# Two token tiles of one expert share a first product of 256 columns in three rounded products

### What does this kernel compute?

```python
logits = x @ w_gate + modality_bias[modality_id]      # layer 2: no bias
e_idx = np.argmax(logits, axis=1)
gate_w = softmax(logits)[np.arange(N), e_idx]
for e in range(E):                                    # E=8, D=384, F=1024
    mask = e_idx == e                                 # layer 2: the first 384 of them
    h = np.maximum(x[mask] @ w1[e], 0.0)
    out[mask] = gate_w[mask, None] * (h @ w2[e])
```

### What was edited?

A plan made on VectorE marks in each tile's code whether it and the next one are of the same expert (`PAIRED`) and whether w1's parts have to be made for it (`FRESH`). Pairs begin at odd tiles in layer 0 and at even ones in layer 1, not before tile 3. In a pair the first product has 256 columns, of both tiles; w1 and x are split in high and low parts in float32r, and three products are summed. Its result comes in four quarters instead of two halves. Tiles that have no partner are done as before. The parts of w1 and x for a pair are made by ScalarE and VectorE in the tile or pair before it. GpSimd gathers two tiles, then scatters two. The warming products behind the plan go from 18 to 10. The core of the diff:

```diff
-    ..., WARM_PLAN, WARM_FIRST = ..., 18, 4
+    ..., WARM_PLAN, WARM_FIRST = ..., 10, 4
+    FQ = FC // 4
+    ALIGN = (1, 0)
+    SPLIT, PAIRED, FRESH, NUMBER = 1, 2, 4, 3
+        w1_hi = sb("w1_hi", [P, DC, F], F32R)
+        w1_lo = sb("w1_lo", [P, DC, F], F32R)
-        xT = sb("xT", [P, DC, T])
+        xT = sb("xT", [P, DC, 2 * T])
+        xT_hi = sb("xT_hi", [P, DC, 2 * T], F32R)
+        xT_lo = sb("xT_lo", [P, DC, 2 * T], F32R)
...
         def all_tiles(...):
+            def two(j):
+                what = ...
+                with eng.If((what & PAIRED) < 1):
+                    single(layer, j, a, what)
+                    with eng.If(j + 1 < count):
+                        one(j + 1, 1 - a)
+                with eng.If((what & PAIRED) > 0):
+                    pair(layer, j, a, what)
...
 # GpSimd, for each two tiles
+                def two(j):
+                    gather(layer, j + 2, a)
+                    gather(layer, j + 3, 1 - a)
+                    scatter_behind(j - 1, 1 - a)
+                    with pool.If(j + 1 < count):
+                        scatter_behind(j, a)
...
 # ScalarE
+            def pair(layer, j, par, what):
+                next_code = load_code(act, layer, j + 2)
+                for q in range(4):
+                    act.wait_ge(h_made[layer], 2 * j + q + 1)
+                    sa.activation(h_hi[:, q * FQ:(q + 1) * FQ, :], p_hq[q % 2][:, :, :], ACT.Relu).then_inc(h_high[layer], 1)
...
+                with act.If((next_code & PAIRED) > 0):
+                    turn_x_high(layer, j + 2, 0)
+                    pieces_of(next_code, range(DC))
+                    scaled_rows(layer, j, par, 0)
...
 # VectorE, plan
+                ts(inside[:, :], iota_p[:, 1:NX + 1], ends[:, E:E + 1], None, ALU.is_lt)
-                stt(code[layer][:, :], enum[:, :], 2.0, split[:, :], ALU.mult, ALU.add)
+                nv.memset(inside[:, 0:3], 0.0)
+                ch.do(nv.memset(inside[:, NX - 1:NX], 0.0))
+                ch.do(stt(paired[...], enew[:, 1:NX], 0.0, inside[...], ALU.is_equal, ALU.mult))
+                ch.do(stt(again[...], enew[...], 0.0, paired[:, 0:NX - 3], ALU.is_equal, ALU.mult))
+                stt(bits1[...], paired[...], float(PAIRED), split[...], ALU.mult, ALU.add)
+                ch.do(stt(fresh[...], again[...], 0.0, paired[...], ALU.is_equal, ALU.mult))
+                ch.do(stt(bits2[...], fresh[...], float(FRESH), bits1[...], ALU.mult, ALU.add))
+                stt(code[layer][...], enum[...], float(1 << NUMBER), bits2[...], ALU.mult, ALU.add)
 # VectorE, tiles
+            def pair(layer, j, par, what):
+                next_code = load_code(dve, layer, j + 2)
+                for q in range(4):
+                    if layer == 0 and q < 2:
+                        row_logits(j - 1, 1 - par, q)
+                    dve.wait_ge(h_high[layer], 2 * j + q + 1)
+                    at = slice(q * FQ, (q + 1) * FQ)
+                    stt(h_lo[:, at, :], p_hq[q % 2][:, :, :], 0.0, h_hi[:, at, :].bitcast(F32),
+                        ALU.max, ALU.subtract).then_inc(h_ready[layer], 1)
+                with dve.If((next_code & PAIRED) > 0):
+                    xT_low(layer, j + 2, 0)
+                    w1_low(next_code, range(DC))
+                    xT_low(layer, j + 3, 1)
+                if layer == 0:
+                    for half in range(2):
+                        row_logits(j, par, half)
+                with dve.If((what & SPLIT) > 0):
+                    by_place(dve, what, split_low)
...
 # TensorE
+            def pair(layer, j, par, what):
...
+                pe.wait_ge(xT_split, seen + 2)
+                pe.wait_ge(w1_ready, DC * n)
+                for q in range(4):
+                    wait_pos(pe, h_ready[layer], 2 * j - 1 + q)
+                    for f in range(FQ):
+                        col = (q * FQ + f) * P
+                        for c in range(DC):
+                            for m, (lhs, rhs) in enumerate(((w1_hi, xT_hi), (w1_hi, xT_lo), (w1_lo, xT_hi))):
+                                last = mm(p_hq[q % 2][:, f, :], lhs[:, c, col:col + P], rhs[:, c, :],
+                                          start=(c == 0 and m == 0), stop=(c == DC - 1 and m == 2))
+                    last.then_inc(h_made[layer], 1)
+                turn_x(layer, j + 2, par)
+                pe.reg_mov(code_next, load_code(pe, layer, j + 2))
+                pe.wait_ge(w2_ready, NPC * (g + 1))
+                product(layer, j, 0, g, 4)
+                turn_x(layer, j + 3, 1 - par)
+                product(layer, j + 1, 1, g, 4)
```

More of the change, by code:

```diff
@@ L211, in chain_program @@
         esplit = sb("esplit", [P, NX])
+        inside = sb("inside", [P, NX])
+        paired = sb("paired", [P, NX])
+        again = sb("again", [P, NX])
+        fresh = sb("fresh", [P, NX])
+        bits1 = sb("bits1", [P, NX])
+        bits2 = sb("bits2", [P, NX])
         enum = sb("enum", [P, NX])
@@ L265, in chain_program @@
         lgr_ps = p_sm[:, 256:256 + E]
+        p_x2 = [p_xt, p_sm]
+        p_o2 = [p_o, p_rk]
+        p_hq = [t[:, :, :].rearrange("p f t -> p (f t)").rearrange("p (f t) -> p f t", t=2 * T) for t in p_h]
         rank_ps = p_rk[:, 0:NT * E].rearrange("p (c e) -> p c e", e=E)
@@ L375, in by_place @@
         def by_place(eng, what, split):
-            g = eng.snap((what >> 1) + 1, min_val=1, max_val=2 * E)
+            g = eng.snap((what >> NUMBER) + 1, min_val=1, max_val=2 * E)
             for place in range(2):
@@ L396, in all_tiles @@
                 before()
-            tile(layer, 0, 0, what)
+            single(layer, 0, 0, what)
             count = eng.snap(last + 1, min_val=1, max_val=NSLOT)
             with eng.If(count > 1):
[L400 to L405, removed]
+                if a:
+                    two(1)
+                else:
+                    one(1, 1)
+            with eng.Fori(1, (NSLOT + 1 - a) // 2) as i:
+                with eng.If(2 * i + a < count):
+                    two(2 * i + a)
             return last
@@ L623, in scatter, with send_and_fetch, scatter_behind, rows_fetched @@
                                       oob_is_err=False).then_inc(rows_sent[layer], 16)
[L625 to L635, removed]
+            def send_and_fetch(layer):
+                pool.wait_ge(plan_known, layer + 1)
+                a = ALIGN[layer]
+                last = pool.value_load(last_tile[layer][0:1, 0:1], min_val=0, max_val=NSLOT - 1)
+                count = pool.snap(last + 1, min_val=1, max_val=NSLOT)
+                def scatter_behind(j, par):
+                    wait_pos(pool, dst_copied[layer], 3 * j)
+                    wait_pos(pool, rows_sent[layer], 16 * j)
+                    scatter(layer, j, par)
+                gather(layer, 2, 0)
+                if not a:
+                    gather(layer, 3, 1)
+                pool.wait_ge(gates_known, layer + 1)
+                pool.wait_ge(out_zeroed if layer else x2_zeroed, 16)
+                def two(j):
[4 more added lines that the diff above has]
+                        scatter_behind(j, a)
+                with pool.If(count > 1):
+                    if a:
+                        two(1)
+                    else:
+                        scatter_behind(0, 0)
+                with pool.Fori(1, (NSLOT + 1 - a) // 2) as i:
+                    with pool.If(2 * i + a < count):
+                        two(2 * i + a)
+                return last
+            def rows_fetched(layer, last):
+                odd = (last >> 1) + 2 if not ALIGN[layer] else ((last + 1) >> 1) + 1
+                even = (last >> 1) + 2 if not ALIGN[layer] else ((last + 1) >> 1) + 2
+                for par, n in enumerate((even, odd)):
+                    pool.wait_ge(x_gathered[par][layer], 16 * n)
             def last_rows(layer, last):
@@ L662, in _ @@
                 gather(0, par, par)
-            last = all_tiles(pool, 0, tile)
+            last = send_and_fetch(0)
             last_rows(0, last)
             pool.wait_ge(rows_sent[0], 16 * (last + 1))
-            for par in range(2):
-                pool.wait_ge(x_gathered[par][0], 16 * ((last + 4 - par) >> 1))
+            rows_fetched(0, last)
             mark(layer_mark, layer_marked)
@@ L673, in _ @@
                 gather(1, par, par)
-            last = all_tiles(pool, 1, tile)
+            last = send_and_fetch(1)
             last_rows(1, last)
             pool.wait_ge(rows_sent[1], 16 * (last + 1))
-            for par in range(2):
-                pool.wait_ge(x_gathered[par][1], 16 * ((last + 4 - par) >> 1))
+            rows_fetched(1, last)
         @block.scalar
@@ L769, in exponentials, with turn_x, turn_x_high, w1_piece @@
                 sa.activation(ex[:, :, :], dif[:, :, :], ACT.Exp).then_inc(exp_done, 1)
-            def turn_x(layer, j):
+            def turn_x(layer, j, half):
                 act.wait_ge(x_turned[layer], j + 1)
```

(176 more changed lines are left out.)

28 lines of the change are left out of this document (20 added, 8 removed).

### What does the profiler show before the change?

The page is one execution under the profiler, slowest core; times in us unless marked ns, Lnnn a source line. Parts: engine busy times, 40 slices in busy tenths (PEclk is TensorE's granted clock), DMA queues, the critical chain, the costliest instruction groups (busy, mean ns, idle before and its releaser), DMA issues.

```text
span 379.8 us, 10390 instructions
## 1 busy us (share of the span) xinstructions
PE 355.1 (93%) x3278; PEld 345.3 (91%) x3279; DVE 209.2 (55%) x559; ACT 136.8 (36%) x285; POOL 165.0 (43%) x291
## 2 busy tenths in 40 slices
PE   7599999989999999999999998799999999999990
PEld 6499998879999999999999997689999999999990
DVE  4767776688888555555555584865114555155110
ACT  4446667505443222221122252015225455255210
POOL 4878885152565222333333361525334433344311
PEclk9989999989999999999999999899999999999997
DMA  7977991469998111111111501089279996591100
GB/s 246 416 269 238 396 356 45 143 163 393 386 396 311 42 42 42 42 42 42 42 42 42 208 18 34 9 264 322 65 233 347 339 342 220 212 346 44 31 21 17
DMA packets 31473, 68.41 MB, mean 180 GB/s; under 512 B 5525, under 2 KB 21188, under 8 KB 31312
## 3 DMA queue, kind: packets, MB, share of 16 engines
q1 hardware_dynamic: 27696, 57.76, 42.4%
q0 software_dynamic: 3744, 10.23, 8.4%
HBM read 59.15 MB, written 10.14 MB: 182 GB/s over the span
## 4 chain that ended last, share of the span: by engine, by line
PE 80%; DMA 6%; issue 4%; POOL 4%; DVE 1%; ACT 1%; SPq 1%; POOLq 0%; ACTq 0%; DVEq 0%
PE p_h L1260 37%; PE p_o L1282 29%; DMA w_sb<-in_moe_w 3%; PE p_sc L1169 3%; PE p_xt L1237 2%; PE p_y L1154 2%; PE p_y L1141 2%; DMA nat<-in_rkv 2%; POOL row_id L372 2%; PE p_o L1091 1%; PE p_tab L1130 1%; PE p_x L1130 1%; PE p_kv L1120 1%; DMA xg<-x_rows,src_idx 1%; POOL sc L561 1%
## 5 line engine op out<-in xcount | busy, mean ns | idle before, releaser
L1260 PE MATMUL p_h<-xT,w_sb 128*128 128x128 f32 x1296 | 149.4, 275 | 1.7 <-ACT xT L683 1.0
L1260 PEld LDWEIGHTS p_h<-xT,w_sb 128*128 128x128 f32 x1296 | 148.4, 192 | 2.4 <-issue 1.3
L1023 DVE SCALAR_TENSOR_TENSOR h_lo<-p_h,h_hi 128x512 fp32r<-128x512 f32 x54 | 37.3, 691 | 75.1 <-ACT h_hi L785 74.0
L1040 DVE CUSTOM_DVE_ANT_0 lg_prod<-y_row,wg_all 128x384 f32<-128x384 f32 x112 | 55.7, 552 | 41.2 <-ACT y_row L795 41.1
L1282 PE MATMUL p_o<-w_hi,h_hi 128*128 x216 | 74.9, 347 | 0.0
L785 ACT ACTIVATE h_hi<-p_h 128x512 fp32r<-128x512 f32 x54 | 32.3, 599 | 112.3 <-PE p_h L1260 112.3
L1282 PE MATMUL p_o<-w_lo,h_hi 128*128 x216 | 72.7, 336 | 0.0
L1282 PE MATMUL p_o<-w_hi,h_lo 128*128 x216 | 72.7, 336 | 0.0
L593 POOL TENSOR_TENSOR dst_mark<-zeros 128x1 f32<-128x1 f32 x54 | 15.4, 285 | 105.2 <-DVE y_row L1040 65.7
L871 DVE TENSOR_TENSOR w_lo<-w_raw,w_hi 128x1024 fp32r<-128x1024 f32 x36 | 41.9, 1220 | 7.5 <-ACT w_hi L683 7.5
L1282 PEld LDWEIGHTS p_o<-w_lo,h_hi 128*128 128x128 f32 x216 | 40.7, 188 | 0.0
(11 more groups left out here) (183 smaller groups left out, 386.8 us busy)
## 6 DMA issues: line engine op xcount, KB each, us to landing
w_raw<-in_moe_w SPq DMA_DIRECT2D x12, 1536.0 KB, 9.5
w_sb<-in_moe_w SPq DMA_DIRECT2D x12, 1536.0 KB, 9.2
nat<-in_rkv SPq DMA_DIRECT2D x11, 576.0 KB, 9.4
krT<-in_kr_by_dim SPq DMA_DIRECT2D x12, 512.0 KB, 8.0
x_rows<-x_rows SPq DMA_DIRECT2D x12, 192.0 KB, 2.1
out<-zeros SPq DMA_DIRECT2D x1, 2304.0 KB, 16.4
wg_all<-in_moe_w_gate_by_expert SPq DMA_DIRECT2D x1, 1536.0 KB, 7.9
xg<-x_rows,src_now POOLq DMA_INDIRECT x27, 4.6
```

Source lines behind the costliest of these rows:

```text
L1023: stt(h_lo[:, at, :], p_h[n][:, :, :], 0.0, h_hi[:, at, :].bitcast(F32), ALU.max, ALU.subtract).then_inc(h_ready[layer], 1)
L1040: last = nv.tensor_tensor_reduce(out=lg_prod[:, n, :], in0=y_row[par][:, 0:DM], in1=wg2_all[:, e, :], op0=ALU.mult, op1=ALU.add, scale=1.0 ...
L1260: last = mm(p_h[half][:, f, :], w1_sb[place][:, c, col:col + P], xT[:, c, :], start=(c == 0), stop=(c == DC - 1))
```

### What were the times without the change?

| what | value |
|---|---|
| median of three runs | 382.9 us |
| the profiled execution: its time, its span | 381.5 us, 379.8 us |
| TensorE busy | 355.1 us (93% of the span) |
| VectorE, GpSimd, ScalarE busy | 209.2, 165.0, 136.8 us |
| granted TensorE clock, mean over the span | 0.979 |
| chain that ended last, share of TensorE | 80% (first product 37%, second 29%) |
| layer 0, tiles 0 to 14; layer 1, tiles 0 to 11 | about 85 to 234 us; 251 to 370 us |

### Did it help?

Run time went up by 4.3%.

The change made the kernel slower: 396.9 us (median of 4 runs, 396.6 to 402.0) against 382.6 us in the same session, a ratio of 1.0426 (95% interval 1.038 to 1.047); the two medians alone stand 1.037 apart, one of the four runs having taken 402.0 us. The profiled execution took 396.6 us, its span 394.8 us, against 381.5 and 379.8 us before.

A forecast was written before the change was run, and what follows sets the result against it. TensorE was taken to set the pace in both expert layers. From 382.9 us, about 18 us saved by seven or eight pairs and 4 us of cost added back gave 369 us, range 363.5 to 376.5.

The forecast's parts named there:

- A pair's first product takes 8.0 to 8.7 us, 8.35 likely: TensorE, expert layers: 72 products of 256 columns replace two tiles' 10.72 us of first products, saving 2.4 us per pair.
- Seven or eight pairs: Six pairs from tiles 3 to 14 of layer 0, 6 with 7 and perhaps 10 with 11 in layer 1; about 18 us.
- The pairs in layer 0 give back 0.3 us each, by the gathers: Layer 0: VectorE's splits delay the scatter and the next pair's gather behind it; 0.3 us for each of six pairs.
- Fresh starts cost 0.6 us each: Where a fresh pair begins, VectorE splits w1 and x beside the logits; 0.6 us for each of three or four starts.
- The plan's five more steps and eight fewer warming products come out even: In the plan: five more steps on VectorE against eight fewer warming products, no net change in time.
- The strongest way to the other side: Pairs' first products: 256 columns cost no less than 384, 12.5 us, 1.8 us lost per pair; kernel 400 us; slower given 0.08.
- as long as no other engine becomes the later one: Both expert layers: TensorE sets the pace, 9.86 us per tile without gap; under this condition its savings shorten the kernel.
- 18 us of saving: Both expert layers: seven or eight pairs, each saving 2.4 us of first products on TensorE, about 18 us.
- 4 us of cost: Expert layers: allowance of 0.3 us for each of six pairs and 0.6 us for each of three or four fresh starts.

### Why was the prediction wrong?

**The main cause.** The forecast was 369 us; the kernel took 396.9 us, 14.3 us more than before. What made it slower is not the new products but the program around them: TensorE stood 10.6 us before the first pair with all its data there. With the instructions that layer 0 never runs taken out, and nothing else changed, this stall was 0.8 us and layer 0 ended 9.8 us earlier: the stall hangs on the code that is jumped over. It moves: the same edit made a 5.0 us stall appear in layer 1, where only the code's place had changed, so the kernel took 394.6 us, the ratio falling from 1.043 to 1.029 (intervals 1.038 to 1.047 and 1.020 to 1.038). With all pairs switched off and the new program left in place, the ratio was still 1.040 (1.030 to 1.050). The run-time decision by itself is not the price: at the second pair the code of the single tiles is jumped over again, and it starts without a gap (148.3 us).

That the wait is for instructions to be fetched is read from the traces, not shown by itself: no releaser is named, and a queue of kind "instruction" (q8) is at work. Four of its packets, 0.07 MB in all, start in the stretch of the stall. With 3.8 MB of zeros and weights moved out of the stretch the first of them started 2.6 us earlier against the end of tile 2, and the stall was 8.1 us; from that packet to the pair's first product it was 8.5 us with the traffic and 8.6 without. In all seven stalls of 5 to 11 us in the traces, a packet of this queue starts 3.9 to 4.9 us before TensorE goes on. Packets alone make no stall: with nothing to jump over two of them still start between 112 and 122 us. Which engine's instructions they carry is not told. The Trainium skill, "Runtime: NRT & Kernel Launch", section "Instruction fetch mechanics", says that prefetch is purely sequential, in blocks of 16 KiB, and that a taken branch to a target outside the window forces a fetch before execution goes on. The trace agrees in kind: the page of the changed kernel counts 23 packets and 0.38 MB in that queue, some 16.5 kB each, and the stall vanished when there was nothing to jump over.

**Point by point.**

- *A pair's first product takes 8.0 to 8.7 us, 8.35 likely.* Right. At full clock a product of 256 columns follows the one before after 0.117 us, 72 of them 8.4 us; with its starts a pair's first product in layer 0 took 8.7 us once VectorE no longer held it. TensorE's saving is real.
- *Seven or eight pairs.* Right: eight.
- *The pairs in layer 0 give back 0.3 us each, by the gathers.* The size was off, and the step named the wrong place. A settled pair took 18.8 us instead of 19.7, so 0.9 us of some 2.3 were kept, and not the gather but the order on VectorE took it: the low part of h behind the logits of the tile before. With that order turned round alone a pair took 17.8 us and the kernel 392.3 us. This is 1.0 us per pair; layer 0 ended 5.7 us earlier by it. The other deduction that the prediction did not have is the second product, 4.25 us instead of 4.17, some 2 us over the 27 tiles; its cause was not tested.
- *Fresh starts cost 0.6 us each.* In layer 1 the first products of the two pairs took 9.4 and 9.1 us instead of some 8.7, so 0.4 to 0.7 us went into waits; the size is right. In layer 0 the first start was the code stall, and the other one, of the last two tiles, left the first product at the 9.8 us of the pairs before it. The pairs of layer 1 took 1.2 and 1.4 us less than two tiles before; tile 0 of that layer, 1.8 us longer at the lower granted clock, took most of it back.
- *The plan's five more steps and eight fewer warming products come out even.* Wrong. The plan on VectorE grew by 1.3 us and TensorE, with fewer warming products, waited for its end (0.97 us in the changed kernel); with the last two tiles unpaired the gap between the layers was still 1.2 us longer than before. Small, but not even. The lower granted clock of tile 0 in layer 1 (7.4 us instead of 5.6) did not come from here: with the same plan and the last two tiles unpaired it took 5.6 us.
- *What the prediction left out: the end of layer 0.* It counted the last two tiles as a pair like any other. As a pair, tile 13's logits, scatter and read-back no longer lie under tile 14's work. The gap between the layers grew from 17.3 to 23.0 us; with the last two tiles unpaired it was 18.5 us, and the kernel took 393.9 us.
- *Also left out:* tile 0 now turns tile 2's rows before its second product, and the chain shows TensorE waiting for their gather, issued at 85.3, until 92.2 us. Tile 1 starts 2.4 us later, of which 0.8 us are there at the start of tile 0. This is read from the chain alone and was not tried.
- *The strongest way to the other side, a 256-column product as dear as a 384-column one.* It did not happen: 117 ns against 177. The kernel came out slower, near the 400 us named for this way, for other reasons.

The step that failed is the condition "as long as no other engine becomes the later one", from which 18 us of saving and 4 us of cost were summed: the prediction checked VectorE and the gathers for throughput and put at nothing what is no engine's work at all and work that was hidden only because two tiles were separate. Measured, this was 10.8 us at the first pair, 5.7 us between the layers and 2.4 us before tile 1. Against these 18.9 us stood a gain of 3.9 us in the rest of layer 0 and none in layer 1, where the prediction had summed 14 us net: in layer 0 the order on VectorE kept 1.0 of the 2.3 us that a pair saves, and the second products and the lower granted clock after the pauses took more.

**What stays open.** The runs show that the stall depends on the code that is jumped over and, in layer 1, on where code stands in the program, not what decides for a given jump whether a stall comes: the loop of layer 1 in the changed kernel jumps too, and its tile 4 starts on time. No kernel with the new program was run in which both layers are free of such a stall, so what the pairs are worth without it was not measured.

### What carries over to other kernels?

A variant of a loop body behind a run-time branch can cost more than its own work: here 10.6 us at the first pass. Add up the instructions that the first pass jumps over, try the kernel without the variants that cannot occur, and look in the whole trace, since here the stall came back in the other layer. When two steps are merged, ask what ran under the second while the first was already done, above all at the end of a phase where another phase waits for it. If a follow-up engine serves several masters, put what the bottleneck waits for ahead of what nobody waits for: turning that order round was worth 1.0 us per pair.

### What did the runs show of the hardware that was not expected?

- What reads as a stall for instructions shows in the profile as "issue": idle time with no releaser, 5.0 to 10.8 us on TensorE, with packets in the queue of kind "instruction" in the same stretch, one of them 3.9 to 4.9 us before TensorE goes on. In the changed kernel it was 10.6 us, 8.1 us with the DMA engines idle at its start, 0.8 us with nothing to jump over.
- Taking instructions out of one layer moved a 5.0 us stall into the other: 5.0 and 5.2 us at tile 4 of layer 1 in the two kernels with the shorter program, none there in the changed kernel.
- A rounded product of 256 columns with its own weights took 117 ns, close to the 112 ns of a full-precision pass of 128 columns: 72 of the one cost 8.4 us where two tiles' 48 full-precision products, of two passes each, cost 10.7 us.
